# Spectral transform of a filter-and-experts kernel: three stages in sequence against two batch pairs interleaved in one block

**Profile.** How to read it: one execution, slowest core, us unless ns; L and a number is a source line. 1 busy time by engine, 2 the same in 40 slices (tenths; PEclk the granted TensorE clock), 3 DMA queues, 4 the chain that set the end, 5 groups by cost and what they waited for, 6 DMA issues and landing times. The chain is left out here.

```text
span 1884.9 us, 35766 instructions
## 1 busy us (share of the span) xinstructions
PE 1422.4 (75%) x11222; PEld 1157.0 (61%) x11223; DVE 1086.9 (58%) x2864; ACT 645.6 (34%) x961; POOL 328.9 (17%) x404
## 2 busy tenths in 40 slices
PE   1659969633244433487999999999299999999997
PEld 0213337432133322386888888888189999999996
DVE  0124413266577777784666777777556656656653
ACT  0101112154411111003555555555244444444442
POOL 1000000000000000002444444442212222222222
PEclk8779989655555555558999999999699999999999
DMA  9755557488622222001111222223411111111110
GB/s 188 221 208 184 194 163 254 147 281 286 221 90 90 67 70 87 3 31 53 38 50 48 74 86 85 88 87 98 131 44 47 52 44 51 45 45 49 47 41 4
DMA packets 91727, 192.97 MB, mean 102 GB/s; under 512 B 10469, under 2 KB 59642, under 8 KB 89844
## 3 DMA queue, kind: packets, MB, share of 16 engines
q1 hardware_dynamic: 76356, 146.98, 24.4%
q0 software_dynamic: 15296, 45.00, 7.7%
HBM read 138.02 MB, written 56.28 MB: 103 GB/s over the span
## 5 line engine op out<-in xcount | busy, mean ns | idle before, releaser
L1350 PE MATMUL two_psh<-two_xT,up_high 128*128 128x256 f16 x1472 | 360.7, 275 | 0.9 <-DVE two_xT L1519 0.9
L1367 PE MATMUL two_psy<-down_high,two_hT 128*128 x1472 | 360.0, 273 | 0.8 <-DVE two_hT L1510 0.8
L1367 PE MATMUL one_psy<-down_high,one_hT 128*128 (+1 forms) x1280 | 317.0, 276 | 0.6 <-DVE one_hT L1510 0.6
L1350 PE MATMUL one_psh<-one_xT,up_high 128*128 128x256 f16 x1280 | 315.5, 275 | 0.8 <-DVE one_xT L1519 0.8
L1350 PE MATMUL two_psh<-two_xT,up_low 128*128 128x256 f16 x736 | 202.1, 275 | 0.0
L1367 PE MATMUL two_psy<-down_low,two_hT 128*128 x736 | 200.6, 273 | 0.0
L1367 PE MATMUL one_psy<-down_low,one_hT 128*128 (+1 forms) x640 | 176.6, 276 | 0.0
L625 PE MATMUL greedy_psx<-greedy_reached,greedy_best_open 128*88 128x77 bf16 (+1 forms) x672 | 67.6, 272 | 143.7 <-DVE greedy_reached L704 143.7
L1350 PE MATMUL one_psh<-one_xT,up_low 128*128 128x256 f16 x640 | 175.9, 275 | 0.0
L1510 DVE TENSOR_TENSOR two_hT<-two_hid,two_hT 128x1024 f16<-128x1024 f32 x92 | 112.4, 1222 | 84.7 <-ACT two_hT L1414 84.7
L1350 PEld LDWEIGHTS two_psh<-two_xT,up_high 128*128 x1472 | 145.0, 99 | 18.2 <-issue 1.1
(11 more groups left out here) (276 smaller groups left out, 2609.8 us busy)
## 6 DMA issues: line engine op xcount, KB each, us to landing
stage<-in_moe_w SPq DMA_DIRECT2D x64, 1024.0 KB, 5.3
two_xg<-x_scratch SPq DMA_DIRECT2D x46, 265.0 KB, 2.7
zr<-z_scratch SPq DMA_DIRECT2D x20, 512.0 KB, 3.7
u_scratch<-ut SPq DMA_DIRECT2D x20, 512.0 KB, 2.8
z_scratch<-zt SPq DMA_DIRECT2D x21, 480.0 KB
uc<-u_scratch SPq DMA_DIRECT2D x21, 480.0 KB
xt<-in_x SPq DMA_DIRECT2D x21, 468.0 KB
y_scratch<-yt SPq DMA_DIRECT2D x21, 468.0 KB
```

Of the source, the lines that this page charges most:

```text
L1350: last = nc.tensor.matmul(psh[:, j, :], weights.up[a][:, bass.ds(e, 1), k * F + j * P:k * F + (j + 1) * P].rearrange("p o f -> p (o f)"), ...
L1367: last = nc.tensor.matmul(psy[:, q, 0:W], hT[s][:, a, j, q * P:(q + 1) * P], weights.down[b][:, bass.ds(e, 1), j, 0:W], start=(j == 0 and ...
```

**Old kernel.**

| what | value |
|---|---|
| median of 3 runs | 1894.72 us (1889.57 to 1898.25) |
| the profiled execution | 1886.75 us, span 1884.9 us |
| mean granted TensorE clock | 0.828 |
| busy: PE, DVE, ACT | 1422.4, 1086.9, 645.6 us |
| DMA | 192.97 MB, mean 102 GB/s |

**Task.**

```python
def _attn_ref(x, filt_r, filt_i):            # x (4, 2496, 256), filters (1249, 256)
    X = np.fft.rfft(x, axis=1)
    F = (filt_r + 1j * filt_i)[None, :, :]
    return np.fft.irfft(X * F, n=x.shape[1], axis=1)

# then, on the 9984 rows of 256:
#   _moe_ref:  greedy routing with a capacity of 1248 rows per expert, 8 experts of 256 -> 1024 -> 256
#   _moe2_ref: argmax routing by cosine, the same sizes
```

**Modification.** The three blocks become one, `spectral_filter`, with a pair of batches (512 columns) as the unit. The columns of the first pair run alone; the rows of the first pair are interleaved with the columns of the second; the rows of the second pair with the inverse columns of the first; the remaining inverse groups (28 of 44) run at the end, in twos. z and u are split by pair, so a row of z in DRAM has 2 KB where it had 4. Tiles for x, z, rows and u have four buffers of half the size. The column matrices are loaded once each, whole. The filter is loaded once (VectorE copies it to the other 64 partitions; before it was loaded twice), in four parts that wait for progress. All loops over it are unrolled. The constants of the routing, with their memsets, and the work of `prepare_gate` move into this block, and `greedy_owner` and `slot_table` lose their loads and memsets of them; the copy of the scores is gone as well.

```diff
--- before.py
+++ after.py
...
+LOTS_ALL = LOTS + 1
+HB = B // 2
+HD = HB * D
+CHUNKS = 4
+INVERSE_FROM = 4
+FILTER_AFTER = 15
...
+def spectral_filter(nc, ins, small, z, u, y, lg, ident_sb, fixed, route, gate_w):
+
+    XR, ZR, PAIRED = 4, 4, NK1 - INVERSE_FROM
+    GROUPS, ROWS = 2 * NG, 2 * NK1
...
+    def columns_in(k):
+
+        if k < 0:
+            return range(NG, NG + 2 * LOT)
+        return range(min(NG + 2 * LOT + k, GROUPS), min(NG + 2 * LOT + k + 1, GROUPS))
...
+        return pair_ps[q % 2] if q < PAIRED else four_ps[q % 4]
+
+    def turn_ps(q):
...
+        return pair_psl[0] if q < PAIRED else pair_psl[(q - PAIRED + 1) % 2]
+
+    def inverse_in(k):
...
+        filt = [sb(f"filt_{c}", [P, NK1, D]) for c in "ri"]
+        mt = sb("mats", [P, 3, P])
+        c1, c4 = sb("c1", [XP, NG, ZP]), sb("c4", [ZP, NG, XP])
...
+        come, go = ([sb(f"{n}{s}", [ZP, LOT * HD]) for s in range(XR)] for n in ("come", "go"))
...
+        zr = [sb(f"zr{s}", [P, HD]) for s in range(XR)]
+        tt = [sb(f"tt{s}", [P, 2, HD]) for s in range(2)]
+        ur = [sb(f"ur{s}", [P, HD]) for s in range(XR)]
+        yT = [sb(f"yT{s}", [P, 2 * HB, P]) for s in range(2)]
...
+        pair_ps = [ps(f"group{s}", [P, HD]) for s in range(2)]
+        psf, psb = [ps(f"psf{s}", [P, HD]) for s in range(2)], [ps(f"psb{s}", [P, HD]) for s in range(2)]
+        psT, psl = ps("psT", [P, 2 * HB, P]), ps("psl", [P, 2, HB, E])
+        pair_psT = [psT, psb[0][:, :].rearrange("p (n t) -> p n t", n=2 * HB)]
...
+            pool.wait_ge(column_product, FILTER_AFTER)
+            pool.dma_start(mt[:, :, :], ins["mats"]).then_inc(mats_in, 16)
+            half = NR // 2
+            for chunk in range(CHUNKS):
+                if chunk == 1:
+                    pool.wait_ge(column_product, NG)
+                elif chunk:
+                    pool.wait_ge(spectrum, (chunk - 2) * KC + 2)
+                ks = slice(chunk * KC, (chunk + 1) * KC)
+                for c, f in enumerate((ins["filt_r"], ins["filt_i"])):
+                    low = f[0:NJ * half, :].rearrange("(k j) d -> k j d", j=NJ)
+                    high = bass.AP(low.tensor, (NJ - chunk * KC) * D, [[NJ * D, half], [-D, KC], [1, D]])
+                    pool.dma_start(filt[c][0:half, ks, :], low[:, ks, :]).then_inc(filt_in[chunk], 16)
+                    pool.dma_start(filt[c][half:NR, ks, :], high).then_inc(filt_in[chunk], 16)
...
+        @block.sync
...
+            def load_x(L):
+                if L >= 2 * LOTS_ALL:
+                    return
+                (q_n, g_n), s = lot_shape(L), L % XR
+                b = L // LOTS_ALL * HB
+                if L >= XR:
+                    sp.wait_ge(column_product, lot_end(L - XR))
+                for q in range(q_n):
+                    first = first_residue(L, q)
+                    sp.dma_start(xt[s][q * NJ:(q + 1) * NJ, :, 0:g_n, :], x_v[:, b:b + HB, first:first + g_n, :]).then_inc(x_in[s], 16)
...
+            def load_row(i):
+                if i >= ROWS:
+                    return
+                h, k = divmod(i, NK1)
+                if k == 0:
+                    z_complete(h)
+                if i >= XR:
+                    sp.wait_ge(spectrum, i + 1 - XR)
+                sp.dma_start(zr[i % XR][:, :], z_v[h][k, :, :]).then_inc(z_in[i % XR], 16)
+
+            def store_row(i):
+                h, k = divmod(i, NK1)
+                sp.wait_ge(copied, i + 1)
+                sp.dma_start(u_v[h][k, :, :], ur[i % XR][:, :]).then_inc(u_out[i % XR], 16)
...
+            def load_u(L):
+                if L >= 2 * LOTS_ALL:
+                    return
+                (q_n, g_n), s = lot_shape(L), L % XR
+                if L % LOTS_ALL == 0:
+                    for r in range(XR):
+                        sp.wait_ge(u_out[r], 16 * (L // LOTS_ALL + 1) * NK1 // XR)
+                if L >= XR:
+                    sp.wait_ge(token_product, lot_end(L - XR))
+                else:
+                    sp.wait_ge(column_product, GROUPS)
+                for q in range(q_n):
+                    first = first_residue(L, q)
+                    sp.dma_start(uc[s][q * NC:(q + 1) * NC, 0:g_n, :], u[L // LOTS_ALL][:, first:first + g_n, :]).then_inc(u_in[s], 16)
...
+            sp.dma_start(c1[:, 0:LOT, :], ins["c1"][:, 0:LOT, :]).then_inc(c1_in[0], 16)
+            load_x(0)
+            sp.dma_start(c1[:, LOT:NG, :], ins["c1"][:, LOT:NG, :]).then_inc(c1_in[1], 16)
+            for L in range(1, XR):
+                load_x(L)
+            for q in range(NG):
+                finished_columns(q)
+            for i in range(XR - 1):
+                load_row(i)
+            for q in columns_in(-1):
+                finished_columns(q)
+            for k in range(NK1):
+                load_row(k + XR - 1)
+                for q in columns_in(k - 1) if k else ():
+                    finished_columns(q)
+                if k:
+                    store_row(k - 1)
+            for k in range(NK1):
+                load_row(NK1 + k + XR - 1)
+                if k == INVERSE_FROM // 2:
+                    for L in range(XR):
+                        load_u(L)
+                for q in inverse_in(k - 1):
+                    finished_tokens(q)
+                store_row(NK1 + k - 1)
+            for q in inverse_in(NK1 - 1):
+                finished_tokens(q)
+            store_row(ROWS - 1)
+            for L in range(LOTS_ALL, lot_of(PAIRED)[0] + XR):
+                load_u(L)
+            for q in range(NK1 - INVERSE_FROM, GROUPS):
+                finished_tokens(q)
+            for L in range(2 * LOTS_ALL - XR, 2 * LOTS_ALL):
+                sp.wait_ge(y_out[L % XR], 16 * lot_dmas(L, XR))
+
...
+        @block.tensor
+        def _(pe):
+            def columns(q):
...
+                    pe.wait_ge(x_in[L % XR], 16 * lot_dmas(L, XR))
+                if q >= 2:
+                    pe.wait_ge(column_rows, q - 1)
+                nc.tensor.matmul(pair_ps[s][0:w * NC, :], c1[0:w * NJ, q % NG, 0:w * NC],
+                                 xt[L % XR][0:w * NJ, :, l, :], start=True, stop=True).then_inc(column_product, 1)
+
+            def forward(i):
+                if i >= ROWS:
+                    return
+                pe.wait_ge(z_in[i % XR], 16 * (i // XR + 1))
+                if i >= 2:
+                    pe.wait_ge(filtered, i - 1)
+                nc.tensor.matmul(psf[i % 2][:, :], mt[:, 0, :], zr[i % XR][:, :], start=True, stop=True).then_inc(spectrum, 1)
+
+            def backward(i):
+                pe.wait_ge(filtered, i + 1)
+                if i >= 2:
+                    pe.wait_ge(copied, i - 1)
+                for c in range(2):
+                    last = nc.tensor.matmul(psb[i % 2][:, :], mt[:, 1 + c, :], tt[i % 2][:, c, :], start=(c == 0), stop=(c == 1))
+                last.then_inc(inverse, 1)
...
+
+            for q in range(NG):
+                columns(q)
+            pe.wait_ge(small_in, 16 * len(small))
+            pe.wait_ge(emb_scaled, 1)
+            for k in range(2):
+                last = nc.tensor.transpose(psl[:, 0, k, :], emb_sq[:, k * P:(k + 1) * P], ident_sb[0:E, 0:E])
+            last.then_inc(emb_turned, 1)
+            pe.wait_ge(route_in, 16 * 5)
+            for q in columns_in(-1):
+                columns(q)
+            pe.wait_ge(mats_in, 16)
+            forward(0)
+            for i in range(ROWS):
+                forward(i + 1)
+                backward(i)
+                if i < NK1:
+                    for q in columns_in(i):
+                        columns(q)
+                else:
+                    for q in inverse_in(i - NK1):
+                        tokens(q)
+            for q in range(PAIRED, GROUPS, 2):
+                product_of(q)
+                product_of(q + 1)
+                if q > PAIRED:
+                    score(q - 3)
+                score(q - 2)
+                turn(q - 1)
+                turn(q)
+            score(GROUPS - 3)
+            turn(GROUPS - 1)
+            score(GROUPS - 2)
+            score(GROUPS - 1)
+
...
+        @block.scalar
+        def _(act):
+            def columns(q):
+                (L, l), w, s = lot_of(q), width(q), q % 2
+                if l == 0 and L >= ZR:
+                    act.wait_ge(z_out[L % ZR], 16 * lot_dmas(L - ZR, ZR))
+                act.wait_ge(column_product, q + 1)
+                nc.scalar.copy(zt[L % ZR][0:w * NC, l, :], pair_ps[s][0:w * NC, :]).then_inc(column_rows, 1)
+
...
+        @block.vector
+        def _(dve):
+            V = nc.vector
+            step = Chain(dve, prep)
+
+            def double(chunk):
+
+                dve.wait_ge(filt_in[chunk], 16 * 4)
+                ks = slice(chunk * KC, (chunk + 1) * KC)
+                for c in range(2):
+                    last = V.tensor_copy(filt[c][NR:P, ks, :], filt[c][0:NR, ks, :])
+                last.then_inc(doubled, 1)
+
+            def mult(i):
+                if i >= ROWS:
```

(203 more changed lines are left out.)

423 lines of the change are left out of this document (236 added, 187 removed).

**After the run.** The kernel now needs 3.1% less time.

The changed kernel takes 1834.95 us (median of 4 runs, 1830.46 to 1838.78), beside 1895.27 us before; the ratio is 0.9692, 95% interval 0.9671 to 0.9713. It is 60 us faster and lies inside the predicted range, 20 us above the predicted time. The two profiled executions are only 48 us apart (spans 1884.9 and 1836.9 us), because that of before was quicker than its timed runs and that of after was the slowest of its four; the trace accounts for those 48 us.

The account below looks back on a forecast made before the run. The DMA was taken to bound the new block: 295 us, above TensorE's 238, with 6 us to start, put the routing at about 302 us instead of 380.80. Saving 79 us gave 1815 us, range 1788 to 1845.

Parts of the forecast that it names:

- putting rows beside columns lets one stage's transfers run under the other's matmuls: Transform's columns, rows and inverse: their differing limits would overlap in one block; no separate size given.
- the DMA bounds: 68 MB at 231 GB/s, 295 us: New transform block: about 68 MB at the best earlier stage's rate takes 295 us, above TensorE's 238 us.
- 6 us to start: Start of the new block: 6 us added to the DMA's 295 us, putting the routing at about 302 us.
- TensorE's 238 us: New block's TensorE work: 187 us for 208 matmuls plus 51 us for transposes and scores.
- the forecast's 0.9 us for a matmul of two records: Columns, rows and inverse: each float32 matmul takes 0.9 us, from eight records in 3.60 us.
- I take the time behind it as unchanged: From the routing's first step, at 380.80 us before, to the end: the time stays the same.
- The feared case: Transform: waits keep TensorE at 1.2 GHz, 238 us become 476, time about 1995 us; chance of slower 0.03.

**Why the prediction came out right, and which steps failed.**

**The direction and the range** were right: 1815 us was forecast with a range of 1788 to 1845, and 1835 us was measured. The forecast said that everything touched lies ahead of the routing of the first expert stage, that this stretch is on the path, and that it gets shorter; all three hold. The size was 79 us and the measured gain 60. That the time fell into the range is in part luck: the overlap of stages, which the forecast gave as the reason, was worth nothing, two terms were off by 20 and 14 us, and the pacing of the filter's load, which it did not price, brought part of the gain.

**The main cause of the gain.** The transform ends earlier: that is 40 of the 48 us between the two traces. Constants that are out of the way give 14 (10 ahead of the weight scan, 4 in the slot table); 4.5 us went back to a longer scan and 1 to the rest. Of the transform's 40 us, 26 lie in the column stage, which ended at 92 us instead of 118 when the changed kernel was run with its stages in sequence and both hand-overs of before; that kernel took 1833.0 us, as much as the changed one. What moved the columns there is the filter's load. With the filter alone loaded as before, 5.2 MB at once in place of 2.6 MB in paced quarters, the columns of that kernel ended at 116 us and it took 16 us more; in the interleaved kernel the old load cost 12 us. Bytes and pacing were not told apart.

The other 23 us of the transform do not hang on the filter: with its old load the last score still came at 337.2 us instead of 360.5, the columns 2 us shorter, the gap behind them 4, the rows 7, the gap ahead of the inverse 5 and the inverse 5. No run divides these 23 us among the smaller unit, the number of buffers and the column matrices loaded whole. More and smaller buffers are needed in the new layout: with two small ones in place of four the changed kernel took 1966.0 us, and with two of seven groups in place of four of three the kernel in sequence took 1915.9 us for 1833.0. Neither is the layout of before; in the second, 23 of the 30 us by which its columns ended later are one wait, 25.5 us where it was 2.6, at a point where one of the two buffers holds a lot of a single group.

The trace of the kernel before was a quick execution. In another trace of the same transform (the kernel before with its scan halved) the last score came at 368.2 us, 7.6 later, and this is most of the 12 us between the 48 of the traces and the 60 of the medians.

**The step "putting rows beside columns lets one stage's transfers run under the other's matmuls" failed.** With all columns ahead of all rows, and all but two of the inverse groups behind them, the kernel took 1837.3 us, and with both full barriers between the stages put back as well 1833.0 us, against 1835.0 us as changed. TensorE's waits for loads (total us, times, longest) up to 330 us were, in the changed kernel,

```profile
PE spec_psf L440 <- DMA spec_zr<-z_scratch: 30.7, 7, 11.0
PE spec_group L431 <- DMA spec_come<-in_x: 25.6, 5, 8.8
```

and in the kernel with barriers

```profile
PE spec_group L431 <- DMA spec_come<-in_x: 32.7, 9, 8.3
PE spec_psf L440 <- DMA spec_zr<-z_scratch: 14.9, 2, 10.5
PE spec_group L465 <- DMA spec_come<-u_scratch: 9.0, 1, 9.0
```

Both make some 56 us. What the interleaving gained at the two hand-overs (waits of 10.5 and 9.0 us with barriers) and in the waits for x, it lost again in waits for rows of z inside the block. A row of z is one load of 256 KB that TensorE soon needs, and SyncE issues it behind lots of x, z and u. The page of the changed kernel gives 6.5 us (median) from issue to landing:

```profile
spec_zr<-z_scratch SPq DMA_DIRECT2D x40, 256.0 KB, 6.5
```

and that of the kernel with barriers, for the same loads, 2.8 us:

```profile
spec_zr<-z_scratch SPq DMA_DIRECT2D x40, 256.0 KB, 2.8
```

The longest wait in the changed kernel, 11.0 us, was for a row issued at 173.5 us, right behind twelve loads of u; a wait of 9.4 us was for a row issued at 83.6 us, behind lots of x and z, when TensorE had already stopped (SyncE's issues, then TensorE):

```profile
78.94 4.56 SPq L319 DMA_DIRECT2D spec_come<-in_x  x3
83.55 0.87 SPq L341 DMA_DIRECT2D spec_zr<-z_scratch  x2
...
168.19 4.85 SPq L361 DMA_DIRECT2D spec_come<-u_scratch  x12
...
173.48 0.43 SPq L341 DMA_DIRECT2D spec_zr<-z_scratch  x1
...
188.71 2.08 PE L440 MATMUL spec_psf<-spec_zr,spec_mats 128*128 128x512 f32 x2 [10.96 <-DMA spec_zr<-z_scratch]
```

The Trainium skill's page "DMA: Bandwidth & Descriptors", section "Queues, rings and completion order", says that each DMA engine consumes the descriptors of a ring in ring order; the trace fits it, with 15 us from that row's issue behind twelve loads of u to its matmul. No run separates this order from a mere sharing of the transfers' rate.

**The step "the DMA bounds: 68 MB at 231 GB/s, 295 us" was mis-sized by 20 us.** With 6 us to start it put the routing at 302 us; it started at 321.8. The bytes were right: 72 us at 232, 121 at 225 and 128 at 191 GB/s are 68 MB. The larger of two totals, TensorE's 238 us and the DMA's 295, is a floor for the block, and it is reached only if that limit is met at all times. Here waits for transfers set the pace up to 193 us and TensorE after that, busy 127.98 of 128 us with the DMA's busy share at 0.60. The block took 321 us at a mean of 213 GB/s. TensorE's total was too low as well: it was busy for 260 us, 132 of them up to 193 us, where the granted clock was 0.83 and 0.87. At 0.45 us for each of the 250 records there (half of the forecast's 0.9 us for a matmul of two records) they would be 112 us, an estimate; so nearly all of the 22 us above 238 arose in that stretch.

**The step "I take the time behind it as unchanged" failed by 14 us.** The routing started 59.0 us earlier, but its third step waits for a scan of 32 MB of weights that starts when the transform ends, and that wait grew from 11.8 to 26.0 us. Not the routing's start but the scan's, which moved from 370.8 to 321.5 us, is on the path. With only half of the weights scanned the changed kernel took 1811.4 us, 24 us less, and the kernel before 1880.7 us, 12 us less than the 1892.7 measured beside it. The gap between them is then 69 us. So of what the constants took between the last score and the routing before (20 us), only the 10 us ahead of the scan counted; the others ran beside it.

**The feared case**, a TensorE starved down to 1.2 GHz all through, did not come: the granted clock was 0.83, 0.87 and 0.98 in the three stretches. The stretches with the lower clock are those in which TensorE waited for transfers. What the clock cost there in all was not measured; behind one stall of 9.4 us it was some 2.5 us.

**What stays open.** The move of the constants was not tried alone; its 14 us are read from the two traces. The 23 us of the transform that remain with the old filter load are not divided among the parts of the new layout, and it was not tried what the new filter load alone would bring in the kernel before.

**What to carry to other kernels.**

Work that starts at the end of a stage you shorten, here a scan of weights, moves with it and can take the lead: follow the path to the next wait that several engines share before booking the gain, and look for what is issued ahead of it on the same queue. When two stages with different limits are merged, put down the limit of each stretch and add the stretches; the larger total is only a floor. Interleaving pays only as far as the loads that the next matmul needs are not issued behind bulk ones. Taking a big early load out of the way of the first tiles paid here without any interleaving, and the new layout needed its four small buffers.

**What the runs showed of the hardware that was not expected.**

In the changed kernel the row that follows an idle stretch of 9.4 us ran at half the clock, as its timeline shows (two records of the matmul took 2.07 us where the next row took 1.02):

```profile
92.27 2.07 PE L440 MATMUL spec_psf<-spec_zr,spec_mats 128*128 128x512 f32 x2 [9.44 <-DMA spec_zr<-z_scratch]
94.13 3.37 PE L447 MATMUL spec_psb<-spec_tt,spec_mats 128*128 128x512 f32 x4
97.34 1.02 PE L431 MATMUL spec_group<-spec_come,spec_c 117*120 117x512 f32 x2
98.20 1.02 PE L440 MATMUL spec_psf<-spec_zr,spec_mats 128*128 128x512 f32 x2
99.06 1.88 PE L447 MATMUL spec_psb<-spec_tt,spec_mats 128*128 128x512 f32 x4
```

The granted clock of its stretch was 0.50, the 1.2 GHz level:

```profile
92.27:94.34 2.07, 2.07 (x3) 1.04 (x4) 0.00 (x0) 0.00 (x0) 0.00 (x0) 0.50 0.24 92
```

The stall cost its own length and some 2.5 us behind it (2.07 + 3.37 for the 1.02 + 1.88 of the next row).

In the columns, which wait for transfers, the DMA's busy share was 0.80 in the first 72 us of the changed kernel, 0.77 in the kernel with its stages in sequence and 0.83 there with the old filter load, all with four buffers. The Trainium skill's page "DMA: Bandwidth & Descriptors", section "Why a DMA increments its semaphore by 16 and not by 1", says that a copy runs on the largest number of engines up to 16 that divides the outer dimension of both sides; copies of 39 or 40 partitions would then use 13 or 10 of the 16, an estimate by that rule. No run here shows how many engines a copy used.
